# Attention and two MLPs on one core: fewer keys per level, level 3 copied by ScalarE, and step 0's first half in another order

## The edit

1. **Fewer keys per level.** Outside step 0's first half the loaded key columns at level `l` are 64 minus 2^l for every level from 1 (62, 60, 56, 48, 32; before 64, 64, 64, 48, 32): the last 2^l keys of a block have no query at that level. In `outer` the weights of stream `a = 0` have 48 columns, not 64, everywhere but in step 0's first half (those of `a = 1` had 48 already).
2. **Level 3 of whole steps** (`c` from 1) is copied by ScalarE, eight copies a visit, instead of masked by VectorE, two predicated copies a visit. `copied_from` says from which level on; the counts that are waited for follow it. A copy's source and destination now begin at the partition below that is a multiple of 32; what this writes too much is overwritten by the next level's copies.
3. **Step 0's first half.** W is loaded ahead of R. VectorE does K times u, `next_k`, `next_w`, and then R times u and `next_r` (before K times u, R times u, `next_k`, `next_r`, `next_w`). ScalarE's plain copy and kept half of K come ahead of those of R. Level 4 is masked ahead of level 5's copy instead of behind it, and that copy is divided: VectorE copies partitions 0 to 31, ScalarE 64 to 95.
4. **Zeros.** The entry of `IDLE` ahead of `y` falls from 512 columns to 256.

```
-    IDLE = (1792, 0, 0, 0, 0, 0, 512, 0, 0, 0, 384)
+    IDLE = (1792, 0, 0, 0, 0, 0, 256, 0, 0, 0, 384)
...
+    def copied_from(c, g):
+        return LV - 3 if c else LV - 2 if g else LV - 1
+
     def masked_at(c, l, g):
-        return 10 * g + 2 * (l + 1) if c == 0 else 2 + 16 * c + (2 * (g + 1) if l == 0 else 4 + 4 * l)
+        return 10 * g + 2 * (l + 1) if c == 0 else 6 + 12 * c + (2 * (g + 1) if l == 0 else 4 + 4 * l)
...
         if c:
-            return 12 * c + (6 if l == LV - 2 else 10)
+            return 28 * c - 18 + (16, 24, 28)[l - (LV - 3)]
...
             g = gs[-1]
-            if kind == "L" and (l < LV - 2 or l < LV - 1 and is_first(c, gs)):
+            if kind == "L" and l < copied_from(c, g):
...
                 load_k(0, 0)
+                load_w(0, 0)
                 load_r(0, 0)
-                load_w(0, 0)
...
-                def first_plain():
-
-                    for x, to, par, loaded in ((K, KU, 0, loaded_k), (R, RU, 1, loaded_r)):
-                        src, dst = (columns(y, (0,)).rearrange("p (n e) -> p n e", e=2)[:, :, par] for y in (x, to))
-                        act.wait_ge(loaded[0], 16)
-                        nc.scalar.copy(dst, src).then_inc(first_copied, 1)
-
-                def keep(l):
+                def first_plain(i):
+
+                    x, to, par, loaded = ((K, KU, 0, loaded_k), (R, RU, 1, loaded_r))[i]
+                    src, dst = (columns(y, (0,)).rearrange("p (n e) -> p n e", e=2)[:, :, par] for y in (x, to))
+                    act.wait_ge(loaded[0], 16)
+                    nc.scalar.copy(dst, src).then_inc(first_copied, 1)
+
+                def keep_k(l):
...
                     nc.scalar.copy(halves(k_of[(l + 1) % 2], l)[1], halves(k_of[l % 2], l)[1]).then_inc(k_kept, 1)
-                    if l == LV - 1:
-                        return
+
+                def keep_r(l):
+
...
+
+                def low_first(x):
+                    act.wait_ge(scored, scored_at(0, LV - 1, 0))
+                    act.wait_ge(masked, masked_at(0, LV - 2, 0))
+                    at = pair_banks(0, x)[0]
+                    src = banks[TB:TB + 32, at * 512:(at + 2) * 512].rearrange("p (a c) -> p a c", a=2)[:, :, 0:8 * 32]
+                    nc.scalar.copy(A[TB:TB + 32, 0:8, :, 32:64].rearrange("p q a j -> p a q j"),
+                                   src.rearrange("p a (q j) -> p a q j", q=8)).then_inc(low_copied, 2)
+
...
                     act.wait_ge(scored, scored_at(c, l, gs[-1]))
-                    act.wait_ge(masked, masked_at(c, LV - 3, gs[-1]))
+                    act.wait_ge(masked, masked_at(c, copied_from(c, gs[-1]) - 1, gs[-1]))
...
                             key = TB * b + 2 * h * m
-                            src = banks[key:key + h, at * 512:(at + 2) * 512].rearrange("p (a c) -> p a c", a=2)[:, :, 0:n * 32]
-                            dst = A[key:key + h, p:p + n, :, (2 * m + 1) * h:(2 * m + 2) * h]
+                            keys = slice(key - key % 32, key + h)
+                            src = banks[keys, at * 512:(at + 2) * 512].rearrange("p (a c) -> p a c", a=2)[:, :, 0:n * 32]
+                            dst = A[keys, p:p + n, :, (2 * m + 1) * h:(2 * m + 2) * h]
...
                 def after(c, x):
-                    if x[0] == "L" and x[1] >= LV - 2:
+                    if x[0] == "L" and x[1] >= copied_from(c, x[2][-1]):
...
                 act.wait_ge(zeros_ready, 1)
-                first_plain()
-                for l in range(LV):
-                    keep(l)
+                first_plain(0)
+                keep_k(0)
+                first_plain(1)
+                keep_r(0)
+                for l in range(1, LV):
+                    keep_k(l)
+                    if l < LV - 1:
+                        keep_r(l)
...
                         split_hi(l // 2 - 1)
+                low_first(FIRST[LV - 1])
...
-                def first_u():
+                def first_u(i):
...
                     by = u_col[0:PP].unsqueeze(2).unsqueeze(1).to_broadcast([PP, 2, NQ, TB])
-                    for x, to, par, loaded in ((K, KU, 1, loaded_k), (R, RU, 0, loaded_r)):
-                        src, dst = (columns(y, (0,)).rearrange("p (b q i e) -> p b q i e", b=2, q=NQ, e=2)[:, :, :, :, par]
-                                    for y in (x, to))
-                        dve.wait_ge(loaded[0], 16)
-                        nc.vector.tensor_tensor(dst, src, by, ALU.mult).then_inc(first_ready, 1)
+                    x, to, par, loaded = ((K, KU, 1, loaded_k), (R, RU, 0, loaded_r))[i]
+                    src, dst = (columns(y, (0,)).rearrange("p (b q i e) -> p b q i e", b=2, q=NQ, e=2)[:, :, :, :, par]
+                                for y in (x, to))
+                    dve.wait_ge(loaded[0], 16)
+                    nc.vector.tensor_tensor(dst, src, by, ALU.mult).then_inc(first_ready, 1)
...
                     dve.wait_ge(scored, scored_at(0, LV - 1, 0))
-                    dve.wait_ge(masked, masked_at(0, LV - 3, 0))
+                    dve.wait_ge(masked, masked_at(0, LV - 2, 0))
                     at = pair_banks(0, x)[0]
-                    for b in range(2):
-                        rows = slice(TB * b, TB * b + 32)
-                        src = banks[rows, at * 512:(at + 2) * 512].rearrange("p (a c) -> p a c", a=2)[:, :, 0:8 * 32]
-                        nc.vector.tensor_copy(A[rows, 0:8, :, 32:64].rearrange("p q a j -> p a q j"),
-                                              src.rearrange("p a (q j) -> p a q j", q=8)).then_inc(low_copied, 2)
+                    src = banks[0:32, at * 512:(at + 2) * 512].rearrange("p (a c) -> p a c", a=2)[:, :, 0:8 * 32]
+                    nc.vector.tensor_copy(A[0:32, 0:8, :, 32:64].rearrange("p q a j -> p a q j"),
+                                          src.rearrange("p a (q j) -> p a q j", q=8)).then_inc(low_copied, 2)
...
                             next_r(c, l, of_next)
-                        if l < LV - 2:
+                        if l < copied_from(c, gs[-1]):
...
                 dve.wait_ge(loaded_u, 16)
-                first_u()
-                next_level(0, 0, (0,))
+                first_u(0)
+                next_k(0, 0, (0,))
+                next_w(0, 0, (0,))
+                first_u(1)
+                next_r(0, 0, (0,))
...
                 mask(0, FIRST[LV - 3])
+                dve.wait_ge(masked, masked_at(0, LV - 3, 0))
+                mask(0, FIRST[LV - 2])
                 low_first(FIRST[LV - 1])
-                dve.wait_ge(low_copied, low_at(0, LV - 1, 0))
-                mask(0, FIRST[LV - 2])
...
-                    rows = TB - (1 << l) if l >= LV - (1 if is_first(c, gs) else 2) else TB
+
+                    rows = TB if l == 0 or is_first(c, gs) and l < LV - 1 else TB - (1 << l)
...
                                 continue
-                            rows = D if a else HB
+
+                            rows = D if a or c or g else HB
...
                         pe.wait_ge(loaded_v[g], 16)
-                    pe.wait_ge(masked, masked_at(c, LV - 2 if is_first(c, x[2]) else LV - 3, g))
+                    pe.wait_ge(masked, masked_at(c, copied_from(c, g) - 1, g))
...
```

## What the kernel has to compute

```
for t in range(768):                                  # batch 4, heads 8, head_dim 48
    y[:, :, t] = r_t @ (state + outer(u * k_t, v_t))
    state = w_t[..., None] * state + outer(k_t, v_t)
x = y as [3072 tokens, 384]
h = x @ w_in;  g = max(h, 0) + alpha * min(h, 0);  x = g @ w_out     # d_ff 2048
h = x @ w_in2; g = h * clip(h + 3, 0, 6) / 6;      out = g @ w_out2
```

## Baseline

| | |
|---|---|
| median of 3 runs | 968.74 us (966.53 to 969.35) |
| the profiled execution's own time | 966.17 us |
| its span in the profile | 964.2 us |
| mean granted TensorE clock | 0.988 of full |
| TensorE (PE) busy with matmuls | 944.4 us, 98% of the span |
| VectorE (DVE) busy | 597.7 us, 62% |
| ScalarE (ACT) busy | 304.2 us, 32% |

### Its profile

How to read it: one execution, slowest core, us unless ns; L and a number is a source line. 1 busy time by engine, 2 the same in 40 slices (tenths; PEclk the granted TensorE clock), 3 DMA queues, 4 the chain that set the end, 5 groups by cost and what they waited for, 6 DMA issues and landing times.

```text
span 964.2 us, 23743 instructions
## 1 busy us (share of the span) xinstructions
PE 944.4 (98%) x10708; PEld 789.4 (82%) x10708; DVE 597.7 (62%) x905; ACT 304.2 (32%) x587; POOL 50.9 (5%) x38
## 2 busy tenths in 40 slices
PE   7999899999999999999999999999999999999998
PEld 5889888888888888888888888888888888888886
DVE  6787958755775686397448994544545445445443
ACT  5565353234233514423333321222122212112211
POOL 0000000000000000000006760000000000000000
PEclk7899999999999999999999999999999999999999
DMA  6952071043005202500005340010010010000000
GB/s 193 267 169 56 4 217 43 4 142 85 35 22 152 88 3 61 167 35 2 3 1 196 97 132 1 1 66 0 1 66 1 29 38 0 33 1 1 33 1 33
DMA packets 18741, 59.76 MB, mean 62 GB/s; under 512 B 2416, under 2 KB 2672, under 8 KB 18640
## 3 DMA queue, kind: packets, MB, share of 16 engines
q1 hardware_dynamic: 18640, 58.25, 19.8%
HBM read 48.80 MB, written 9.44 MB: 60 GB/s over the span
## 4 chain that ended last, share of the span: by engine, by line
PE 83%; DVE 2%; ACT 1%; issue 1%; DVEq 0%
PE banks L1017 37%; PE banks L1002 37%; PE banks L881 4%; PE banks L948 1%; PE banks L932 1%; PE banks L907 1%; PE banks L894 1%; PE banks L960 1%; DVE S L681 0%; DVE S L683 0%; ACT Yt L473 0%; ACT KU L401 0%; DVE A L645 0%; ACT A L401 0%; DVE pos L749 0%
## 5 line engine op out<-in xcount | busy, mean ns | idle before, releaser
L1017 PE MATMUL banks<-gh,wsp 128*128 128x512 f32 (+1 forms) x1248 | 397.7, 376 | 0.9 <-DVE y2T L791 0.9
L1017 PEld LDWEIGHTS banks<-gh,wsp 128*128 128x128 f32 x1248 | 230.3, 188 | 43.5 <-DVE gl L760 1.1
L1017 PE MATMUL banks<-gl,wsp 128*128 128x512 f32 (+1 forms) x624 | 232.7, 373 | 0.0
L765 DVE SCALAR_TENSOR_TENSOR pos<-pos,banks 128x512 f32<-128x512 f32 x96 | 66.0, 688 | 175.2 <-ACT pos L523 175.2
L523 ACT ACTIVATE pos<-banks,three 128x512 f32<-128x512 f32 x96 | 66.3, 691 | 283.9 <-PE banks L1002 283.9
L1002 PE MATMUL banks<-xh_even,wsp 128*128 128x512 f32 (+1 forms) x672 | 153.7, 364 | 0.1
L749 DVE SCALAR_TENSOR_TENSOR pos<-neg,minus_slopes,pos 128x512 f32<-128x512 f32 (+1 forms) x112 | 86.3, 770 | 105.0 <-ACT pos L514 105.0
L1002 PE MATMUL banks<-xh_odd,wsp 128*128 128x512 f32 x576 | 148.2, 392 | 0.0
L1017 PEld LDWEIGHTS banks<-gl,wsp 128*128 128x128 f32 x624 | 117.5, 188 | 19.7
L1002 PEld LDWEIGHTS banks<-xh_even,wsp 128*128 128x128 f32 x672 | 114.0, 188 | 20.4 <-ACT xh_even L479 0.8
L1002 PEld LDWEIGHTS banks<-xh_odd,wsp 128*128 128x128 f32 x576 | 106.9, 188 | 22.3
(11 more groups left out here) (70 smaller groups left out, 650.4 us busy)
## 6 DMA issues: line engine op xcount, KB each, us to landing
stage<-in_w_dram SPq DMA_DIRECT2D x32, 384.0 KB, 3.2
K<-in_k_dram SPq DMA_DIRECT2D x12, 448.0 KB, 3.8
R<-in_r_dram SPq DMA_DIRECT2D x12, 448.0 KB, 7.0
W<-in_w_dram SPq DMA_DIRECT2D x12, 448.0 KB, 4.9
KU<-in_k_dram SPq DMA_DIRECT2D x11, 448.0 KB, 4.2
A<-in_r_dram SPq DMA_DIRECT2D x11, 448.0 KB, 5.9
V<-in_v_dram SPq DMA_DIRECT2D x12, 384.0 KB, 7.0
xin<-x_dram SPq DMA_DIRECT2D x6, 768.0 KB, 5.9
```

The lines of the kernel that those rows point to most:

```text
L765: nc.vector.scalar_tensor_tensor(out=pos[:, j], in0=pos[:, j], scalar=6.0, in1=psum[i % HR], op0=ALU.min, op1=ALU.mult).then_inc(g_ready, 1)
L1017: last = nc.tensor.matmul(psum[YBANK + window][:, 0:n], w_[a][:, window * 128:(window + 1) * 128], g_[b], start=(f == 0 and j == 0), stop= ...
```

## A guess before measuring

PE was taken to bound steps 2 to 5, VectorE 10 to 20 and 40 to 60 us. Front 1.2, step 1 1.5 and steps 2 to 5 2.55 sum to 5.25 us: 963.5 us, range 960.0 to 966.6.

## Timing with the edit

The kernel needs nearly the same time, 0.43% less.

The changed kernel takes 963.5 us (median of 4 runs, 961.8 to 963.72), the kernel before 968.5 us in the same comparison; the ratio is 0.9957 with a 95% interval of 0.9945 to 0.9969, which is 3.0 to 5.3 us. It was forecast at 963.5 us, faster. The profiled execution took 963.65 us with a span of 961.7, against 966.17 and 964.2 before.

A forecast was written before the change was run, and what follows sets the result against it.

The forecast's parts named there:

- the front's 1.2: Step 0's first half: about 2.1 us earlier, of which the half-speed clock takes some back, leaving 1.2 us.
- its upper end of 0.23: Between `y` and `kv`: fewer key columns save at most 0.23 us a visit; 0.15 was taken.
- columns cost nothing: Rival on key columns: narrower weight loads take as long as 64, only 2.0 to 2.4 us gained, 966.4 us; chance 0.1.
- 0.86 us of waiting: Step 1, level 4: PE waited 0.86 us for VectorE's masks; with ScalarE copying level 3, all of it is gained.
- The columns' 0.38 and 0.3 in step 1: Step 1: fewer columns at levels 1 to 3 save 0.38 us, and two `kv` visits save 0.3.
- 1.5 and 2.55 us: Gains after the front: 1.5 us in step 1, 2.55 us in steps 2 to 5.
- There only what starts VectorE's row of work earlier, or shortens it, counts: Stretches 10 to 20 and 40 to 60 us: VectorE is nearly always busy, so only its row of work matters.
- the 0.7 at the loads: Start of step 0: W loaded ahead of R and reordered first operations gain 0.7 us on VectorE.
- The 1.35 at the end: End of step 0's first half: masks moved, copy divided and fewer zeros start `y` 1.35 us earlier.
- nothing of this half reads: Step 0's first half: the weight tile waiting for level 0 is issued 1.4 us later, with no reader on the path.
- the clock returns earlier: Rival at the front: 2.4 GHz returns at 27 us, not 30.6; sum 7.6 us, 961.1 us; chance 0.15.
- ScalarE's rival: Level 3 copies hold up level 4, from 0.78 us a copy in steps 2 to 5; 974.8 us at 1.0; chance 0.04.

The follow-up runs named there:

- SP's list earlier: Changed kernel with the weight tile, V and later loads in SP's list waiting for R's landing, not level 0's scores: ratio 0.9947 to the kernel before.
- the loads put off: Changed kernel with four loads of step 1 (K, W, R, V of group 0) moved behind unit 0's last weight tile: ratio 0.9948 to the kernel before.
- the copies made twice: Changed kernel with each of ScalarE's eight level 3 copies made twice, the second behind a wait for the first: ratio 1.0072 to the kernel before.
- the old order of loads: Changed kernel with R loaded ahead of W again and VectorE's and ScalarE's first operations in old order: ratio 0.9945 to the kernel before.

## Looking back

### Why the prediction was right, and where it was not

- **Time and direction:** 963.5 us forecast, 963.5 measured. The agreement is partly luck: 5.25 us were forecast, the ratio makes it 4.2 (3.0 to 5.3), and the front's 1.2 did not come.
- **Fewer keys: right, a little small.** Visits were forecast at 2.02, 1.96 and 1.86 us and took 2.01, 1.96 and 1.86. `kv` was put at 0.15 less and gave 0.21, near its upper end of 0.23. The prediction had taken it by its mean of 56 columns; but 1.15 is what a level of 64 columns and 8 pairs takes (1.14 in before), and 0.94 about what one of 48 takes (0.92), so it fits that the wider loads set the pace. The rival "columns cost nothing" is out.
- **Level 3 in step 1: right.** 0.86 us of waiting and 0.22 of level 3 itself were forecast; the interval between the levels shrank by 1.11. The copies were put at 3.0 us and took 2.59. In steps 2 to 5 nothing waits for them. The columns' 0.38 and 0.3 in step 1 are less sure: with the columns alone nothing of them was left at step 2.
- **Behind 70 us in all:** 1.5 and 2.55 us were forecast, 4.05; the pieces of the profiles give 4.2 against the profile that the prediction used, 4.4 against the mean of the two.
- **The front: wrong.** The step that failed is "There only what starts VectorE's row of work earlier, or shortens it, counts", and with it the 1.2 us that were carried to the end. VectorE's row did start earlier: its `next_k` stood 1.55 us ahead at 37.50 (39.05 before), more than the 1.1 to 1.2 of the sum, and 1.27 ahead at 53.79. Then PE held it up, by 2.49 us in that execution and by 1.3 to 3.0 us in all nine with these edits. The prediction had no term for PE's pauses, though the earlier trace rows showed one of 1.19 us. The first half's edits alone are worth 0.6 us at best.
- **The start of `y` was right by luck:** forecast at 22.6, measured 22.75. Of its two terms the 0.7 at the loads did come if it is counted from K's landing (the operation on level 1's K stood 4.59 us behind it, before 5.45). But K landed 1.06 us later, so that operation came at 10.91 and not 10.0, and at level 4's start nothing was left (17.97 and 17.63 in two profiles, 17.78 and 17.71 before). The 1.35 at the end were 0.75, since ScalarE's half of the copy held `y` for 0.51 us. The absent pause of 1.19 us in level 5 made up for both. The first MLP tile was forecast at 28.6 and came at 29.14, because of the late load that the prediction had said "nothing of this half reads" on the path.
- **The clock:** it rose at 28.1 us and not at 30.6, part of the way to the rival "the clock returns earlier" (27). It says little of the edits, for in the five profiles without them it rose between 28.0 and 30.6, in the nine with them between 24.3 and 31.3. In two of these it rose at 24.3 (SP's list earlier, alone and with the loads put off), and their times are not apart from the changed kernel's.
- **ScalarE's rival:** its mechanism is real (the copies made twice), but its price list was too kind: level 4's 0.78 us a copy was given as the point in steps 2 to 5, and at 6.2 us a visit, which is that point, each of these steps already lost 1.4 us over the relus. At 0.32 us a copy it does not come to it.

The trace of the start bears on what the Trainium skill says of the clock (TensorE: Matmul & The Clock Gate, section "What's actually happening"): the watching of activity runs free of the kernel's start. PE's weight loads among the zeros stand 0.85 us apart and then 0.43 in this execution; in the profile of before they stayed 0.85 apart to the last. (The windows give these zeros a granted clock of 1.00 all the same, so "granted in full until about 10.1 us" in the prediction is the column's word, not the spacing's.) PEld's timeline, changed kernel:

```profile
4.03 0.29 PEld L873 LDWEIGHTS banks<-gl 128*128 128x128 f32 x1 [0.52 <-issue]
4.56 0.19 PEld L873 LDWEIGHTS banks<-gl 128*128 128x128 f32 x1 [0.24 <-issue]
4.99 0.19 PEld L873 LDWEIGHTS banks<-gl 128*128 128x128 f32 x1 [0.24 <-issue]
```

The same instructions, started at the same times up to 4.03 us, reached the full clock at another moment; the trace agrees with the page.

**What stays open:** why PE's instructions come later with the first half's edits. One pause stands behind the 51st instruction of level 1's first 64 in all fourteen profiles, with 0.6 to 2.5 us, so the list sets the place, and how late the packet lands the length. No single pause is longer in every profile that has the edits (level 1's was 0.6 us with those edits alone), but the distance from the first MLP tile to the second `y` is: 39.8 us and more in all of them, with the old order of loads 40.2, against 38.5 at most without. That PE runs ahead of its instructions where it was held up by VectorE before would fit and was not tested. Whether the key columns with level 3 and no more (962.0 us, 0.9938) beat the changed kernel is within the intervals too; no version here is shown to be faster than it.

### What to carry to other kernels

Columns of loaded weights that no result needs are time wherever PE's list is full: 0.027 us for each of a visit of 128 small instructions, and in steps 2 to 5 it arrived undiminished. Work won ahead of a stretch that has another limit must be followed through that stretch: compare two later marks of the trace, not only the place that was edited, and ask whether the engine that sets the pace now waits where it did not. Where pauses without a releaser stand at even distances in an engine's list, look at the instruction queue. And where executions differ by 2 to 3 us, profile the unchanged kernel twice before a term of one microsecond is read off a pair of traces.

### What the runs showed of the hardware

- A ScalarE copy from PSUM of 256 elements takes as long on 24 partitions as on 8: 359 and 364 ns.

```profile
L468 ACT COPY A<-banks 8x256 f32<-8x256 f32 x20 | 7.3, 364 | 30.8 <-PE banks L904 30.5
L468 ACT COPY A<-banks 24x256 f32<-24x256 f32 x20 | 7.2, 359 | 0.0
```

- PE paused for its own instructions: 0.2 to 2.8 us each, at multiples of some 253 recorded instructions, ending 1.3 to 1.8 us after a 16 KB packet of the instruction queue had landed. Every profile here has such pauses ahead of 75 us; behind 75 us before, the changed kernel and the key columns with level 3 have none.
- The granted clock of PE fell to half in the middle of dense MLP work: for 3.4 us, from 1.7 us after a pause of 1.56 us; for 3.4 us, from 0.15 us after one of 1.88; and for 6.8 us (loads put off), from within one of 1.89. The length of the pause alone does not decide it, for one of 2.49 us (SP's list earlier) had no such fall.
- A level visit's time follows its loaded weight columns in steps down to 2: 64, 62, 60 and 56 columns gave 2.07, 2.01, 1.96 and 1.86 us for 128 instructions.
